# Two chunked delta-rule steps at once beside a feed-forward layer: the first half of a second step's key products is issued behind the outputs, and its mask two slots earlier

## The edit

For pairs p >= 1 the first half of the products of step 2p + 3, issued so far in slot 27, goes into slot 24, where it stands directly behind the update and the outputs of the pair. Its mask, issued so far right with it, stands at the head of slot 25, ahead of that slot's inverse steps. In slot 26 stand "keep" (`xt_lo`), and "up" and "lo" as in each even slot; "rank" is in slot 28. The second half stays in slot 30 with its mask. Pair 1, whose chain runs two slots later, has both two slots later as well. Pair 0 is not touched, and the last pair forms no such products.

```diff
@@ -368,7 +368,7 @@
-        GRAM_AT = {13: (2, 0), 19: (2, 1), 25: (3, 0)}, {6: (2, 0), 12: (2, 1), 27: (3, 0), 30: (3, 1)}
+        GRAM_AT = {13: (2, 0), 19: (2, 1), 25: (3, 0)}, {6: (2, 0), 12: (2, 1), 24: (3, 0), 30: (3, 1)}
@@ -465,8 +465,11 @@
                         n, a = GRAM_AT[p > 0][at]
                         if 2 * p + n < T:
                             s["gram"](2 * p + n, a)
-                            if p:
+                            if p and at != 24:
                                 s["mask"](2 * p + n, a)
+                    if p and at == 25 and 2 * p + 3 < T:
+
+                        s["mask"](2 * p + 3, 0)
                     if g == 0 and z in MASK_AT:
                         s["mask"](*MASK_AT[z])
```

## The computation

```python
def _attn_ref(q, k, v, beta):              # B, H, S, D = 4, 8, 768, 48
    k_n = k / (np.linalg.norm(k, axis=-1, keepdims=True) + 1e-06)
    state = np.zeros((B, H, D, D))
    for t in range(S):
        kt, vt, bt = k_n[:, :, t], v[:, :, t], beta[:, :, t, None]
        y[:, :, t] = np.einsum('bhd,bhde->bhe', q[:, :, t], state)
        v_old = np.einsum('bhde,bhd->bhe', state, kt)
        state = state + bt[:, :, :, None] * np.einsum('bhd,bhe->bhde', kt, vt - v_old)
    return y

def _moe_ref(x, w_in, w_out):              # x (3072, 384), w_in (384, 2048)
    h = x @ w_in
    return (h / (1 + np.exp(-h))) @ w_out

def _moe2_ref(x, w_skip, w_gate, w1, w2):  # 8 experts, 384 -> 1024 -> 384
    # rows with x @ w_skip > 0 go through their best expert; x + gate * y
    ...
```

## Baseline

| | |
|---|---|
| median of 3 runs | 797.79 us (796.81 to 798.81) |
| profiled execution, its own time | 794.83 us |
| its span | 792.8 us |
| TensorE matmul (PE) busy | 761.8 us, 96% |
| VectorE (DVE) busy | 544.1 us, 69% |
| ScalarE (ACT) busy | 353.0 us, 45% |
| GpSimd (POOL) busy | 121.7 us, 15% |
| mean granted TensorE clock | 0.994 of full speed |

### Its profile

One profiled execution on the slowest core, in us unless ns is written; L12 is line 12 of the kernel. 1 busy time (PEld: TensorE's weight loads), 2 busy tenths in 40 slices (PEclk: granted clock), 3 DMA queues, 4 the chain that ended last, 5 costly groups with the idle time before them and its releaser, 6 DMA issues.

```text
span 792.8 us, 28609 instructions
## 1 busy us (share of the span) xinstructions
PE 761.8 (96%) x12073; PEld 696.8 (88%) x12073; DVE 544.1 (69%) x1347; ACT 353.0 (45%) x1018; POOL 121.7 (15%) x293
## 2 busy tenths in 40 slices
PE   5968999999999999999999999999999999999996
PEld 3547888999899999999999999999999989999996
DVE  7888888778677786778767687643424467777762
ACT  3734433534335343443434435253443555555551
POOL 2000000001020010201002010010102125544453
PEclk9989999999999999999999999999999999999999
DMA  8772121222301223122230211211005336777611
GB/s 280 244 240 73 31 73 47 89 69 70 102 24 68 69 68 103 42 69 76 69 95 24 68 50 52 85 43 49 22 25 196 119 124 211 217 234 229 216 30 32
DMA packets 48093, 79.82 MB, mean 101 GB/s; under 512 B 5788, under 2 KB 35666, under 8 KB 47968
## 3 DMA queue, kind: packets, MB, share of 16 engines
q1 hardware_dynamic: 44544, 73.07, 28.5%
q0 software_dynamic: 3424, 4.93, 2.2%
HBM read 66.55 MB, written 12.80 MB: 100 GB/s over the span
## 4 chain that ended last, share of the span: by engine, by line
issue 64%; DMA 12%; PE 9%; POOL 9%; DVE 5%; POOLq 1%; ACT 0%; SPq 0%; DVEq 0%
DMA id_table<-token,slot 5%; DMA out<-kv_t,ids_all 5%; POOL idle L707 3%; POOL kq_t L768 2%; DVE inv L1434 1%; DVE outer L1431 1%; POOL id_table L752 1%; POOL out L794 1%; PE psum L1030 1%; PE psum L1057 1%; PE psum L1081 1%; POOL kq_t L820 1%; PE psum L1059 1%; PE psum L1058 1%; DVE bp L1412 1%
## 5 line engine op out<-in xcount | busy, mean ns | idle before, releaser
L1057 PE MATMUL psum<-xt_hi,w_hi 128*128 128x256 f32 (+1 forms) x768 | 223.2, 291 | 2.7 <-DVE xt_lo L1589 1.0
L1058 PE MATMUL psum<-xt_lo,w_hi 128*128 128x256 f32 (+1 forms) x768 | 215.5, 281 | 0.0
L1059 PE MATMUL psum<-xt_hi,w_lo 128*128 128x256 f32 (+1 forms) x768 | 215.3, 280 | 0.0
L1227 ACT ACTIVATE h_raw<-psum 128x256 f32<-128x256 f32 x192 | 73.8, 384 | 313.4 <-PE psum L1059 311.7
L1479 DVE TENSOR_TENSOR h_lo<-h_raw,h_hi 128x256 fp32r<-128x256 f32 x192 | 81.5, 425 | 159.1 <-ACT h_hi L1228 157.0
L1057 PEld LDWEIGHTS psum<-xt_hi,w_hi 128*128 128x128 f32 x768 | 145.2, 189 | 10.8 <-DVE h_lo L1609 2.6
L1059 PEld LDWEIGHTS psum<-xt_hi,w_lo 128*128 128x128 f32 x768 | 146.1, 190 | 0.0
L1058 PEld LDWEIGHTS psum<-xt_lo,w_hi 128*128 128x128 f32 x768 | 145.5, 189 | 0.0
L1081 PE MATMUL psum<-w_hi,h_hi 128*128 128x394 f32 x384 | 138.1, 360 | 0.8 <-DVE h_lo L1479 0.8
L1083 PE MATMUL psum<-w_hi,h_lo 128*128 128x394 f32 x384 | 131.1, 341 | 0.0
L1082 PE MATMUL psum<-w_lo,h_hi 128*128 128x394 f32 x384 | 131.0, 341 | 0.0
(11 more groups left out here) (187 smaller groups left out, 1061.7 us busy)
## 6 DMA issues: line engine op xcount, KB each, us to landing
kq_t<-kq SPq DMA_DIRECT2D x24, 512.0 KB, 3.3
bp<-moe_w SPq DMA_DIRECT2D x24, 512.0 KB, 5.5
kv_t<-kv SPq DMA_DIRECT2D x24, 384.0 KB, 3.1
bp<-moe_w SPq DMA_DIRECT2D x24, 384.0 KB, 5.1
kd<-kq SPq DMA_DIRECT2D x20, 256.0 KB, 3.4
x_table<-x_sb SPq DMA_DIRECT2D x13, 392.0 KB, 3.2
out<-x_sb SPq DMA_DIRECT2D x12, 384.0 KB, 3.4
dg<-moe_w SPq DMA_DIRECT2D x8, 384.0 KB, 3.7
```

The lines of the kernel that those rows point to most:

```text
L1057: m(out, hi, x_hi, start=first, stop=False)
L1058: m(out, hi, x_lo, start=False, stop=False)
L1059: return m(out, lo, x_hi, start=False, stop=last)
L1227: a_.activation(h_raw[i % 2][:, :], up_ps[i % 2][:, 0:G2], ACT.Silu)
```

## Measured

Run time went up by 1.0%.

The changed kernel takes 804.87 us (median of 6 runs, 802.79 to 806.57) where the kernel before takes 797.37 us (6 runs, 794.4 to 799.36). The ratio is 1.0101, with a 95% interval of 1.0081 to 1.012: slower by 7.5 us. The work is the same (28,609 instructions in both), and so is the granted TensorE clock (0.994 before, 0.993 after).

A forecast was written before the change was run, and what follows sets the result against it. TensorE was taken as the limit. Terms: -2 us saved, +1 us for the banks, perhaps +0.5 for the ranking, about -0.5 us in sum; predicted 797.1 us, range 794.3 to 800.5.

The forecast's parts named there:

- TensorE is the limit: From 120 to 560 us TensorE shows waits of 1.5 us in all; only time between matmul groups and new waits count.
- The saving, 0.2 us a pair: On TensorE, key products behind the small outputs no longer stand alone between wide matmuls: about 0.2 us, 2 us in ten pairs.
- The wait for the banks that the state update reads: Key products on TensorE overwrite banks the state update reads: wait near 0.1 us, up to 0.4; +1 us in the sum.
- The wait of the ranking products: Mask on VectorE delays xt_lo, which TensorE's ranking products need; slack 1.3 us falls to about nothing: 0 to 0.3 us a pair.
- The key load does not bind: The key load, issued behind the queries, lands before slot 24 and does not bind; no cost.
- The strongest way to the other side: VectorE meets bank and ranking waits fully, 0.4 and 0.3 us in ten pairs, 7 less 2 saved: about 803 us; slower 0.22.

## Looking back

### Why the prediction was wrong, and what the time went to

The prediction was 797.1 us with a range of 794.3 to 800.5, no change that counts; measured were 804.87 us against 797.37. The main cause: VectorE finishes `xt_lo`, the low part of the pair's outputs, 1.75 to 1.87 us later than before, where TensorE's ranking products, which overwrite what `xt_lo` reads, could bear 1.15 to 1.30 us. So TensorE stands idle ahead of them in each of eight pairs of steps. Ahead of those products its idle time went from 1.6 to 6.9 us in the stretch from 120 to 560 us.

- **TensorE is the limit, so only its gaps and new waits count.** Right. The ten pairs grew by 7.40 us in the trace, of the 7.5 measured, with the same instructions.
- **The saving, 0.2 us a pair, because the small products no longer stand alone between wide ones.** Right. Where nothing else bound, the time of a pair fell by 0.19 to 0.21 us, in the changed kernel's pair 10 and in five pairs of the kernel that has products and mask in one slot. Where TensorE waits for VectorE anyway the saving is only more idle time, so in pairs 2 to 9 of the changed kernel it brought nothing. The Trainium skill, "TensorEngine Tiling (Array Packing)", section Key Properties, says that a change of tiling mode drains TensorE. The trace agrees that a change has a price: the first wide matmul behind the small products took 0.45 us for 0.34.
- **The wait for the banks that the state update reads, near 0.1 us, at most 0.4.** Right for most pairs, wrong for one. In pairs 3, 7 and 9 the wait was 0.1 us, in pairs 2, 4, 5, 8 and 10 nothing, and in pair 6 it was 0.4. I had read one pair and taken it for all: in pair 1 TensorE waited 1.61 us, and this pair grew by 1.43 us. With pair 1 left as it was, the kernel took 802.56 us, ratio 1.0069 in place of 1.0101; in its trace pair 1 is 2.9 us shorter than in the changed kernel's, of which 1.3 us is not this wait and differs from trace to trace.
- **The wait of the ranking products, 0 to 0.3 us a pair and 0.5 us in all.** This is the term that failed. The mechanism was the right one, but the size was not: TensorE's idle time ahead of these products grew by 0.6 to 0.8 us in each of eight pairs, 5.3 us in all. I moved the end of the first half of `xt_lo` by the mask alone, 1.2 us, to "near 408.8", just ahead of the 408.91 at which the ranking products start. Two things are missing. First, the signal takes 0.19 us from VectorE to TensorE, so the slack, the delay that the ranking products can bear, was 1.15 us in that pair and not 1.3. Second, and this is the larger, I had taken for granted that VectorE would reach slot 25, where the mask stands, when it did before. Ahead of the mask stands slot 24's `h_lo`, the low part of a feed-forward product. TensorE now issues that product behind the key products, so `h_lo` comes 0.73 us later, and VectorE idles 2.93 us until then, with the mask's input long ready. The delays add up: 0.73 + 1.23 = 1.96 us by the parts, 1.87 by the trace. Less the slack of 1.15 that is 0.72 us, by which the ranking products start later in pair 7, and this pair grew by 0.69. In the even pairs the slack was 1.30 us and the ranking products start 0.44 us later (pair 4); a second wait, 0.2 us for the next `h_lo`, brings them to about 0.7 too.
- **Each delay alone is within the slack.** With the products early and the mask in its old slot the kernel took 797.92 us (ratio 1.0022), and most of what was left of the loss is the wait in pair 1. With the mask in slot 25 and the products behind the feed-forward product, it took 797.87 us (1.0015). The kernel before with an unused VectorE operation of 1.21 us in slot 25 took 798.43 us (1.0037); with one of 1.88 us it took 804.4 us (1.0101). In pair 7 the first leaves the ranking products where they were; the second moves `xt_lo` by 1.80 us and them by 0.65, which is 1.80 - 1.15. That this total equals the changed kernel's is in part luck, since 1.5 us of it is another wait in pair 1 and 0.7 us one in pair 5.
- **The wait is not the ranking products' own.** With them one slot later the kernel still took 804.01 us (1.0096): 3.0 us of waits for the next `h_lo` and 1.7 us for the routing's result stood in their place. Everything that VectorE makes behind the mask is late, and several of its users have little slack.
- **The key load does not bind.** Right: with the products and so the load early, but the mask out of the way, the changed kernel's loss was gone but for 1.8 us.
- **"The strongest way to the other side", 803 us.** This was a sum of waits of 0.3 and 0.4 us in all ten pairs, and the side was the right one. What came was nearly nothing at the banks in most pairs and 0.6 to 0.8 us more idle time at the ranking products in eight. With slack that by its own count went down to nothing, the prediction should have given this side more than 0.22.

The forecast's own terms add up to 0.5 us less than the kernel before, 797.3 us, where it says 797.1; nothing hangs on that. Pair 6 grew by 1.15 us, more than the rest, because a wait of 0.39 us for the state update comes on top; the same wait stands in every trace with the products directly behind the outputs. What stays open: pair 3 grew by 0.93 us. It varied by some tenths between runs at a wait for which the trace shows only "issue", ahead of the products on freshly loaded keys.

### What to carry to other kernels

When an operation moves in an engine's order, follow what stands ahead of it there: an engine that takes its work in order holds a ready operation behind one that waits, so the moved one starts with its predecessor's input and not with its own. When one change delays two things on the way to the same result, add the delays before comparing them with the slack, and measure the slack up to where the waiting engine goes on, the signal's way included. Put the dependent operation ahead of the waiting one, where the idle time is: with the mask moved ahead of `h_lo`, from the second pair on, the kernel took 795.4 us, 0.9981 of the time before.

### What the runs showed that I had not expected

- The slack acts almost as a hard edge, and the time of a pair tells it to a few hundredths: in pairs 7 and 9, with a slack of 1.15 us, an operation of 1.21 us more on VectorE, which moved `xt_lo` by 1.12, cost 0.04 us or nothing, and one of 1.88 us, which moved it by 1.80, cost 0.65. VectorE was busy for 69% of the span, and beyond the slack its time was paid in full.
- Pairs of the same loop differ in their slack, 1.15 us in pair 7, 1.30 in pair 4 and 0.8 more than in pair 7 in pair 10, by the length of the inverse steps ahead of `xt_lo`. The even pairs lost about as much as the odd ones only because a second wait of 0.2 us came behind. A sum that gives the right time of a pair need not have the right waits in it.
- In pair 7 of the changed kernel VectorE idles for 2.93 us ahead of `h_lo`, and a mask of 1.23 us fits in there: with it ahead of `h_lo`, VectorE still waited 0.51 us for the input of `h_lo`. The Trainium skill, "PSUM — Partial Sum Buffer", section Engine vs sequencer instructions, calls VectorE's queue strictly first in, first out. The trace agrees: the mask's products ended near 411.9, and it started at 414.42, behind the `h_lo` of 413.96.
- With products and mask in one slot, the same move costs 1.4 us in one pair and gives 0.2 us back in five others, because in pair 1 the inverse steps fill VectorE ahead of the state update. One pair of a trace does not stand for all.
